# Looping and reordering the attention iterations of a retention, MLP and spatial gating kernel

## The edit

The inner iterations become a loop over pairs of iterations on ScalarE, VectorE and TensorE, with the semaphore targets computed from the loop's register. The order within an iteration changes on all three: the key-value products of the first four chunks come right behind the first scores, the second half of the transposes behind the second scores, the down projection between the two halves of the outputs; VectorE builds the first four states right behind the first mask, and decays the next queries before it forms the rest of p; ScalarE copies the outputs' first half before it rounds p. TensorE's wait for `u_done` in `turn` stays only for the last iteration.

```diff
@@ ScalarE
-            def slot(i):
-                k = i % 2
+            def slot(i, k):
                 sc_copy(i, 0)
                 xn_copy(i - 1, 0)
+                sc_copy(i, 1)
                 xn_copy(i - 1, 1)
-                sc_copy(i, 1)
+                xt_copy(i, 0, k)
                 p_round(i - 1)
-                xt_copy(i, 0, k)
                 xt_copy(i, 1, k)
...
-            for i in range(1, NI - 1):
-                slot(i)
+            with act.Fori(0, NI // 2 - 1) as j:
+                slot(2 * j + 1, 1)
+                slot(2 * j + 2, 0)
@@ VectorE
-            def slot(i):
-                k, pair = i % 2, i // 2
+            def slot(i, k, pair, last_pair):
                 mask_a(i, 0, k, pair)
+                states(i, 0, NC - 2, k)
                 xn_rest(i - 1, 0)
+                mask_a(i, 1, k, pair)
                 xn_rest(i - 1, 1)
-                mask_a(i, 1, k, pair)
-                states(i, 0, NC - 2, k)
                 states(i, NC - 2, NC - 1, k)
+                decay_q(i + 1, 1 - k, pair + k)
                 p_rest(i - 1)
-                decay_q(i + 1, 1 - k, (i + 1) // 2)
-                u_add(i - 1, (i - 1) // 2, 1 - k)
+                u_add(i - 1, last_pair, 1 - k)
...
-            for i in range(1, NI - 1):
-                slot(i)
+            with dve.Fori(0, NI // 2 - 1) as j:
+                slot(2 * j + 1, 1, j, j)
+                slot(2 * j + 2, 0, j + 1, j)
@@ TensorE
-                if g and i:
+                if g and isinstance(i, int) and i == NI - 1:
                     pe.wait_ge(u_done, 2 * i - 1)
...
-            def slot(i):
-                k, pair = i % 2, i // 2
+            def slot(i, k, pair):
                 scores(i, 0, k, pair)
+                kv(i, 0, NC - 2, k, pair)
                 turn(i - 1, 0, 1 - k)
+                scores(i, 1, k, pair)
+
                 turn(i - 1, 1, 1 - k)
-                scores(i, 1, k, pair)
-                kv(i, 0, NC - 2, k, pair)
+
                 kv(i, NC - 2, NC - 1, k)
+                outputs(i, 0, k)
                 down(i - 1)
-                outputs(i, 0, k)
                 outputs(i, 1, k)
                 up(i - 1)
...
-            for i in range(1, NI):
-                slot(i)
+            with pe.Fori(0, NI // 2 - 1) as j:
+                slot(2 * j + 1, 1, j)
+                slot(2 * j + 2, 0, j + 1)
+            slot(NI - 1, 1, NI // 2 - 1)
```

More of the change, by code:

```diff
@@ L473, in _ @@
             xn_copy(NI - 2, 0)
+            sc_copy(NI - 1, 1)
             xn_copy(NI - 2, 1)
-            sc_copy(NI - 1, 1)
             split_u(0, range(0, 2))
+            xt_copy(NI - 1, 0, 1)
             p_round(NI - 2)
-            xt_copy(NI - 1, 0, 1)
             split_u(0, range(2, 3))
@@ L716, in _ @@
             mask_a(NI - 1, 0, 1, NI // 2 - 1)
+            states(NI - 1, 0, NC - 2, 1)
             xn_rest(NI - 2, 0)
+            mask_a(NI - 1, 1, 1, NI // 2 - 1)
             xn_rest(NI - 2, 1)
-            mask_a(NI - 1, 1, 1, NI // 2 - 1)
-            states(NI - 1, 0, NC - 2, 1)
             states(NI - 1, NC - 2, NC - 1, 1)
+            rest_u(0, range(0, 2))
             p_rest(NI - 2)
-            rest_u(0, range(0, 2))
             rest_w1(0, 0, 0)
```

## The program it belongs to

```python
for t in range(S):                                    # _attn_ref
    state = gamma[None, :, None, None] * state + np.einsum('bhd,bhe->bhde', k[:, :, t], v[:, :, t])
    y[:, :, t] = scale * np.einsum('bhd,bhde->bhe', q[:, :, t], state)
...
h = xt @ U @ V                                        # _moe_ref: U is 768x32, V is 32x768
u = x + h.transpose(0, 2, 1)
ch = np.maximum(u @ w_ch1, 0.0) @ w_ch2               # 512 -> 2048 -> 512
return (u + ch).astype(np.float32)
...
h = np.maximum(x @ w_in, 0.0)                         # _moe2_ref
u, v = (h[..., :d_ff // 2], h[..., d_ff // 2:])
v_n = (v - mu) / np.sqrt(var + 1e-06)
v_s = np.einsum('ts,bsd->btd', w_spatial, v_n) + b_spatial[None, :, None]
gated = u * v_s
return (gated @ w_out).astype(np.float32)
```

## Baseline

| | |
|---|---|
| median of 3 runs | 487.08 us (486.91 to 487.95) |
| the profiled execution: its time, and its span | 487.95 us, 486.2 us |
| instructions in the profile | 7182 |
| TensorE matmul busy | 472.6 us (97%) |
| VectorE busy | 200.9 us (41%) |
| ScalarE busy | 169.3 us (35%) |
| GpSimd busy | 101.6 us (21%) |
| TensorE's share of the chain that ended last | 89% |
| granted TensorE clock | full, in all 40 slices |

### Its profile

How to read it: one execution, slowest core, us unless ns; L and a number is a source line. 1 busy time by engine, 2 the same in 40 slices (tenths; PEclk the granted TensorE clock), 3 DMA queues, 4 the chain that set the end, 5 groups by cost and what they waited for, 6 DMA issues and landing times.

```text
span 486.2 us, 7182 instructions
## 1 busy us (share of the span) xinstructions
PE 472.6 (97%) x2736; PEld 405.6 (83%) x2736; DVE 200.9 (41%) x339; ACT 169.3 (35%) x301; POOL 101.6 (21%) x87
## 2 busy tenths in 40 slices
PE   4999989999999999999999999999999989999997
PEld 3788878888888888888888888888888879999997
DVE  3888886322326533222223531223222873521530
ACT  1444355323336424323233413233232741222212
POOL 1554521232223211222222111222221050000000
PEclk9999999999999999999999999999999999999999
DMA  7999932600000000000000005000002000011003
GB/s 287 414 319 319 330 138 90 256 0 0 0 1 1 0 1 0 0 0 0 0 1 2 0 1 226 0 0 0 0 0 88 0 1 1 1 65 66 0 1 129
DMA packets 8150, 33.30 MB, mean 68 GB/s; under 512 B 832, under 2 KB 2496, under 8 KB 5824
## 3 DMA queue, kind: packets, MB, share of 16 engines
q1 hardware_dynamic: 8128, 32.98, 18.3%
HBM read 29.84 MB, written 3.15 MB: 68 GB/s over the span
## 4 chain that ended last, share of the span: by engine, by line
PE 89%; DVE 4%; DMA 4%; SPq 1%; ACT 1%; issue 1%; POOLq 0%; POOL 0%; DVEq 0%
PE bank L1022 10%; PE bank L937 9%; PE bank L939 9%; PE bank L938 9%; PE bank L927 9%; PE bank L929 9%; PE bank L928 9%; PE bank L1037 7%; PE bank L951 2%; PE bank L956 2%; PE bank L952 2%; DMA ident<-eye 2%; PE bank L817 2%; DMA w1raw<-w 2%; PE bank L983 1%; PE bank L982 1%
## 5 line engine op out<-in xcount | busy, mean ns | idle before, releaser
L338 POOL TENSOR_TENSOR w2l<-w2raw,w2h 128x512 fp32r<-128x512 f32 x48 | 63.9, 1332 | 214.2 <-ACT w2h L437 214.2
L670 DVE SCALAR_TENSOR_TENSOR hl<-bank,hh 128x512 fp32r<-128x512 f32 x48 | 33.2, 691 | 167.8 <-ACT hh L443 167.8
L927 PE MATMUL bank<-uth,w1h 128*128 128x512 f32 x192 | 75.0, 391 | 0.9 <-DVE utl L660 0.7
L929 PE MATMUL bank<-uth,w1l 128*128 128x512 f32 x192 | 74.7, 389 | 0.0
L928 PE MATMUL bank<-utl,w1h 128*128 128x512 f32 x192 | 74.7, 389 | 0.0
L937 PE MATMUL bank<-hh,w2h 128*128 128x512 f32 x192 | 74.7, 389 | 0.0
L938 PE MATMUL bank<-hl,w2h 128*128 128x512 f32 x192 | 74.7, 389 | 0.0
L939 PE MATMUL bank<-hh,w2l 128*128 128x512 f32 x192 | 74.7, 389 | 0.0
L443 ACT ACTIVATE hh<-bank 128x512 fp32r<-128x512 f32 x48 | 28.7, 598 | 89.1 <-PE bank L929 89.1
L437 ACT ACTIVATE w2h<-w2raw 128x512 fp32r (+1 forms) x48 | 30.2, 630 | 66.3 <-PE bank L939 66.3
L927 PEld LDWEIGHTS bank<-uth,w1h 128*128 128x128 f32 x192 | 36.1, 188 | 8.9 <-DVE utl L660 1.1
(11 more groups left out here) (86 smaller groups left out, 682.9 us busy)
## 6 DMA issues: line engine op xcount, KB each, us to landing
att<-attn SPq DMA_DIRECT2D x7, 1152.0 KB, 8.5
w1raw<-w SPq DMA_DIRECT2D x4, 1024.0 KB, 7.9
w2raw<-w SPq DMA_DIRECT2D x4, 1024.0 KB, 8.4
att<-attn SPq DMA_DIRECT2D x10, 384.0 KB, 5.8
out_T<-stage SPq DMA_DIRECT2D x7, 384.0 KB, 2.3
tab<-decay SPq DMA_DIRECT2D x8, 258.0 KB, 5.0
winraw<-w_in SPq DMA_DIRECT2D x1, 2048.0 KB, 11.4
wsp_raw<-w_sp SPq DMA_DIRECT2D x1, 1920.0 KB, 7.3
```

Source lines behind the costliest of these rows:

```text
L338: nc.gpsimd.tensor_tensor(w2l[k][:, :], w2raw[:, f, :], raw(w2h[k])[:, :], ALU.subtract).then_inc(w2_lo, 1)
L670: nc.vector.scalar_tensor_tensor(out=hl[k][:, :], in0=hid_ps[k][:, :], scalar=0.0, in1=raw(hh[k])[:, :], op0=ALU.max, op1=ALU.subtract).th ...
L927: mm(hid_ps[k][:, :], w1h[k][:, s], uth[t % 2][:, c, :], start=(c == 0), stop=False)
L929: m = mm(hid_ps[k][:, :], w1l[k][:, s], uth[t % 2][:, c, :], start=False, stop=(c == CT - 1))
```

## On the chip

Slower: a run takes 1.3% more time than it did.

The changed kernel takes 493.01 us (492.41 to 494.12, 4 runs) against 487.0 us before (486.91 to 487.95, 4 runs). The ratio is 1.0134, with a 95% interval of 1.0107 to 1.0161: 5 to 8 us slower. In all, 29 executions of the changed kernel are on record, from 492.4 to 495.7 us: 16 at a mean granted clock of 0.999 or more, with a median of 492.7 us, and 13 at 0.993 to 0.997, with a median of 495.0 us. All of the difference lies in the attention part, which the change touches. From the first MLP matmul to the end the profiled executions take 486.2 - 69.07 = 417.1 us before and 491.0 - 74.28 = 416.7 us after.

The account below looks back on a forecast made before the run. TensorE was taken as the bound, with 7.30 us of work in a 7.30 us attention iteration. The sum was 487.1 - 0.5 (idle time) + 2.4 (two new exposures) + 0.6 (loops) = 489.6 us; predicted 489.5 us, range 486.5 to 493.5 us.

Parts of the forecast that it names:

- the late up projection: Attention iterations: up projection has only second outputs before it, query decay (1.19 us) precedes rest of p; 0.2 us in each of 6.
- Late down projection: Attention iterations: down projection needs both xn rests with more VectorE work ahead of them; 0.2 us in each of 6.
- The same matmuls cost the same: TensorE in attention: same matmuls issued after the change, 7.30 us of work an iteration, so reordering only gives back idle time.
- The loops: Loop over iterations: wait constants become register values, sequencer not far ahead; 0.1 us more an iteration, plus 0.6 us.
- The gain at the ends: TensorE's idle time in iterations 1 and 7: about 0.3 us and 0.2 us less, minus 0.5 us in all.

## Looking back

### Why the prediction was wrong in size

Predicted were 489.5 us and slower; measured were 493.0 us. The direction holds and the size doesn't: 2.4 us were forecast, and 6 us came.

**The main cause.** VectorE decays the next queries before it forms the rest of p, and TensorE's up projection needs the rest of p. With only these two steps put back in their old order the kernel took 489.0 us, 4.0 us less; with only these two swapped in the kernel before it took 491.4 us against 487.65 us, 3.8 us more. In the changed kernel the profile puts 3.0 us of idle time of the up projection down to the rest of p.

**The step that failed: the late up projection, right in mechanism and mis-sized.** The prediction named this wait and put it at 0.2 us in each of 6 iterations, 1.2 us in all; it measured 4.0 us. In iterations 2 to 6 TensorE's idle time is 0.31 us each, and with the two steps put back an iteration is 0.40 us shorter (7.98 to 7.58 us). In the kernel before, the rest of p was ready 0.87 us ahead of the up projection, less than the 1.19 us of the decay that was put in front of it. In iteration 1 the idle time is 1.43 us, and with the two steps put back iteration 2 starts 2.15 us earlier (24.18 against 26.33 us); that part was missed. The prediction gave every iteration the same 0.2 us, without asking when the query decay can run. It waits for the decay table of the next pair, and in iteration 1 the table came at about 22.9 us, with the DMA engines full. Before, the rest of p was done at 22.47 us, ahead of the decay, and TensorE didn't wait. An instruction in a queue brings its own waits with it, and whatever stands behind waits too. The 1.19 us of the decay were also one sample of a length that depends on its neighbour: 0.83 us alone, 2.05 us in the changed kernel, where it starts 0.19 us after GpSimd's key decay of 1.56 us. The Trainium skill says on its page "SBUF — State Buffer", section "SBUF: two separate sides", that a VectorE operation with two SBUF inputs and a GpSimd operation that reads SBUF take turns at an exclusively held port pair. The trace agrees roughly: the decay ends 2.24 us after GpSimd's starts, where the two one after the other would take 1.56 + 0.83 = 2.39 us.

**Late down projection: wrong.** The prediction gave 0.2 us an iteration to the wait for the rounded transposes. In the changed kernel no matmul of the down projection stands idle before it; only its weight load waits for 0.17 us, hidden behind running matmuls. The 1.2 us of this term are zero, and they hid part of the miss above: that the sum came within 3.5 us is in part luck.

**The same matmuls cost the same: wrong.** The prediction took TensorE's 7.3 us of work as fixed. Six transposes in one group take 0.80 us and in two groups of three 0.96 us, with no wait in either. Put together again, the iterations fell from 7.58 to 7.43 us and the time by about 0.9 us, from a ratio of 1.0024 to one of 1.0006. The 0.1 us an iteration above the 7.33 us before that is left then stands with the key-value products in two groups and the moved down projection; which of them costs it was not run.

**The loops: not settled.** Predicted were 0.6 us. With the rest of p first, unrolling all three loops is worth 489.03 - 488.66 = 0.4 us. In the changed kernel, where TensorE has just waited, the turn of its loop shows as 0.70 us between the up projection and the scores instead of 0.55 us; where it has not waited, the turn can't be seen. But unrolling all three loops of the changed kernel gave 2.1 us, 490.9 us (four executions) against 493.0 us, and against its executions at full clock (492.7 us) still 1.8 us, of which the traces show 0.65 us. TensorE's loop alone unrolled gave nothing clear (492.3 us in its one execution at a clock of 0.999). So the loops and the order on VectorE cost more together than each by itself: with the loops unrolled, the order is worth 2.3 us. Why is open.

**The gain at the ends: about right in sum, not in place.** Predicted were 0.3 us less in iteration 1 and 0.2 us less in iteration 7. Iteration 7 to the first MLP matmul takes 74.28 - 66.54 = 7.74 us against 69.07 - 60.57 = 8.50 us before, so 0.76 us less: its wait of 0.58 us is filled. In iteration 1 the wait of the second scores for a mask was 1.36 us in one execution and 0.45 us in another, against 0.87 us before, and whatever came of it drowned in the wait for the table.

**The clock: not in the sum.** In 13 of 29 executions of the changed kernel TensorE's mean clock was at 0.997 or below, with a median of 495.0 us against 492.7 us for the others. So the fall explains why the times spread over 3 us, and not why the kernel is slower: at full clock it is still 5.7 us above the kernel before. Two profiled executions show a fall. In the changed kernel it began at about 19 us, after a wait of 1.36 us for a mask, and cost nothing, since TensorE waited for the rest of p anyway. With only TensorE's loop unrolled it came behind the 2.33 us of idle time before the up projection, where twelve scores took 1.59 us instead of 0.94 us and the iteration about 1.5 us more. Elsewhere idle times of 1.36 to 2.01 us had no fall behind them. With the rest of p first, in three forms of the kernel, 32 executions were all at 0.999 or more. The Trainium skill, "TensorE: Matmul & The Clock Gate", section "Part 1: The HAM clock gate", says that the throttled clock is the default and that activity releases it; the trace agrees in that both falls came behind idle time and the full clock came back while TensorE was busy.

**Where the time stands.** Ratios to the kernel before: changed 1.0134; rest of p first 1.0030; also unrolled 1.0024; also transposes together 1.0006. The parts, in this order of putting back, are the order on VectorE with what it does to the clock and with the loops (1.0 point), the loops (0.1 or less) and the split transposes (0.2). Nothing that was moved on TensorE gained in iterations 2 to 6: TensorE had no idle time there that a new order could fill.

### What to carry to other kernels

Before a step is moved in an engine's queue, list what it waits for in its worst iteration, not the typical one: everything behind it inherits that wait, and here one late table load cost about as much as five iterations of small waits (1.43 us of idle time against five times 0.31 us). Put the step that the bottleneck engine waits for ahead of the one that is only needed an iteration later, even if the gap looks long enough. Where the bottleneck has no idle time in the steady state, a reorder has nothing to gain there; count the number of groups of matmuls too, not only their work.

### What was not expected of the hardware

- Six transposes of 128x128 took 0.80 us in one group and 0.96 us in two groups of three: 0.16 us more for the second group, with nothing waited for.
- The turn of a loop on TensorE showed as 0.15 us where the engine had just waited for 0.31 us, and not at all where it hadn't waited.
- A VectorE multiplication of 128x640 took 0.83 us alone and 2.05 us when it started inside a GpSimd multiplication of the same size (1.56 us).
- Nearly equal idle times of TensorE had unequal results for its clock: behind 2.33 us and behind 1.36 us it fell towards 1.2 GHz, behind 2.01, 1.55, 1.43, 1.37 and another 1.36 us it didn't.
